# Plain weight parts of a gated layer: made inside the first pair of blocks instead of stored by the first block

### What is the reference?

```python
# attention: kv = k^T v; out = q kv; out / rms(out) * g_norm
# experts:   out[mask] = gate_w[mask] * (relu(x[mask] @ w1[e]) @ w2[e])
def _moe2_ref(x, w_gate, w_val, w_out):      # x 4608x512, w 512x1536, w_out 1536x512
    gate = 1.0 / (1.0 + np.exp(-(x @ w_gate)))
    val = x @ w_val
    return (gate * val @ w_out).astype(np.float32)
```

### What does the change do?

There are two places for mixes, used by pieces in turn; the even one takes the room of `gv3`, which moves onto `gv0`. The first block stores only the mixes. The output weights of the next piece are asked for ahead of the gate and value weights of the piece after it. In the first pair, each group's plain quarters are loaded raw from the weights (`part_raw`), split there into the high and low parts straight into `st`, and stored from `st` to `mixes` for the later pairs; `st` loads only its mixes from DRAM then. The loads of the second pair's tokens (`yin`, whose room `part_raw` uses) move from the first pair's fourth group to its end.

```diff
-    gv = [Place(ew_base + 16384 * n)(f"gv{n}", ...) for n in range(4)]
+    gv = [Place(ew_base + 16384 * (n % 3))(f"gv{n}", ...) for n in range(4)]
+    mix_even = Place(ew_base + 16384 * 3)("mix_even", [128, 2, 4, 2, 2, 128], F32R)
-    mix = high_part("mix", [128, 2, 4, 2, 2, 128], F32R)
+    mix = [mix_even, high_part("mix_odd", [128, 2, 4, 2, 2, 128], F32R)]
+    part_raw = [Place(at_yin + 4096 * n)(f"part_raw{n}", [128, PART // 128, 128], F32) for n in range(RAWS)]
+    part_raw.append(Place(low_part.at)("part_raw_first", [128, PART // 128, 128], F32))
...
+        def part_slot(f):
+            return (f - 1) % RAWS if f > 0 else RAWS
...
-            def store_plain(n):
-                sp.wait_ge(glo_made, 3 * n + 2)
-                for w in range(2):
-                    src = gv[n][:].bitcast(F32).rearrange("p f w s d x -> p f w (s d x)")[:, :, w, 256:1024]
-                    dst = mixes[2 * n:2 * n + 2, :, 768 * w:768 * w + 768].rearrange("f p x -> p f x")
-                    sp.dma_start(dst, src).then_inc(b_out if n < 4 else b_out_late[n - 4], 16)
+            def load_part(f):
+                n = part_slot(f)
+                cols = slice(128 * f, 128 * f + 128)
+                sp.dma_start(part_raw[n][:, 0:2], val_v[:, 2:4, cols]).then_inc(part_in[n], 16)
+                sp.dma_start(part_raw[n][:, 2:6], gate_v[:, :, cols]).then_inc(part_in[n], 16)
+            def store_part(f):
+                sp.wait_ge(part_lo_made, f + 1)
+                sp.dma_start(mixes[f, :, 0:2 * PART], st[f % 2][:, 0:2 * PART].bitcast(F32)).then_inc(part_out[f % 2], 16)
...
             for n in range(PIECES):
-                if n < 4:
-                    store_plain(n)
+                if n + 1 < PIECES:
+                    load_wo(n + 1)
                 if n + 2 < PIECES:
                     load_glu(n + 2)
-                if n + 1 < PIECES:
-                    load_wo(n + 1)
                 if n == 5:
                     mixed(n)
                     load_y(0, n - 4)
+                    sp.wait_ge(glo_made, 3 * PIECES)
+                    load_part(0)
                 store_mixes(n)
                 if n == 4:
                     load_y(0, n - 4)
-                if n >= 4:
-                    store_plain(n)
-            sp.wait_ge(b_out, 16 * 8)
             for n in range(SUPERS * GC):
...
+                if n < GC:
+                    if n % 2 == 0:
+                        for op in range(4):
+                            sp.wait_ge(t_out[n // 2 % 2][op], 16 * (n // 4 + 1))
+                    sp.dma_start(st[n % 2][:, 2 * PART:MIX].bitcast(F32), mixes[f, :, 2 * PART:MIX]).then_inc(st_in[n % 2], 16)
+                    if n == 0:
+                        sp.wait_ge(a_raw, 4)
+                        for m in range(1, RAWS + 1):
+                            load_part(m)
+                    store_part(n)
+                    if 0 < n < GC - RAWS:
+                        load_part(n + RAWS)
+                else:
+                    if n < GC + 2:
+                        for p in range(2):
+                            sp.wait_ge(part_out[p], 16 * (GC // 2))
+                    sp.dma_start(st[n % 2][:].bitcast(F32), mixes[f]).then_inc(st_in[n % 2], 16)
+                more = n // GC if n == GC else n // GC + 1
+                if n == GC or (n > GC and f == 3 and more < SUPERS):
+                    sp.wait_ge(a_raw, 8 * (more - 1) + 4)
                     for t in range(2):
-                        load_y(n // GC + 1, t)
+                        load_y(more, t)
...
+            def high_part_of(f):            # ScalarE
+                if f < 2:
+                    act.wait_ge(pe_gv, 10 + 2 * f)
+                else:
+                    act.wait_ge(pe_p, 7 * (f - 1))
+                    act.wait_ge(part_out[f % 2], 16 * (f // 2))
+                slot = part_slot(f)
+                act.wait_ge(part_in[slot], 32 * ((f - 1) // RAWS + 1) if f > 0 else 32)
+                nc.scalar.copy(st[f % 2][:, 0:PART], part_raw[slot][:].rearrange("p c x -> p (c x)")).then_inc(part_hi_made, 1)
...
                     nc.scalar.copy(z[:], bank_of(f, 0)).then_inc(z_made, 1)
+                    if isinstance(i, int) and i == 0 and f + 1 < GC:
+                        high_part_of(f + 1)
...
+            def low_part_of(f):             # VectorE
+                dve.wait_ge(part_hi_made, f + 1)
+                nc.vector.tensor_tensor(st[f % 2][:, PART:2 * PART], part_raw[part_slot(f)][:].rearrange("p c x -> p (c x)"),
+                                        st[f % 2][:, 0:PART].bitcast(F32), ALU.subtract).then_inc(part_lo_made, 1)
...
                     nc.vector.tensor_tensor(u, u, bank_of(f, 3), ALU.add).then_inc(u4_made, 1)
+                    if isinstance(i, int) and i == 0 and f + 1 < GC:
+                        low_part_of(f + 1)
...
+                    if isinstance(i, int) and i == 0:   # TensorE, ahead of the products
+                        pe.wait_ge(part_lo_made, f + 1)
```

More of the change, by code:

```diff
@@ L67, in moe_program @@
     PIECES = GC // 2
-    MIX = 2 * 768 + 4 * 512
+    PART = 768
+    MIX = 2 * PART + 4 * 512
+    RAWS = 4
     SUPERS = (NB - 1) // 2
@@ L281, in small @@
         return place(name, [128, BLK], F32)
-    gv = [Place(ew_base + 16384 * n)(f"gv{n}", [128, 2, 2, 2, DC, 128], F32R) for n in range(4)]
+    gv = [Place(ew_base + 16384 * (n % 3))(f"gv{n}", [128, 2, 2, 2, DC, 128], F32R) for n in range(4)]
+    mix_even = Place(ew_base + 16384 * 3)("mix_even", [128, 2, 4, 2, 2, 128], F32R)
     high_part = Place(ew_base + UNITS * 2 * 4096)
@@ L298, in moe_program @@
     graw0 = Place(ahead.at)("graw0", [128, 2, DC, 256], F32)
+    at_yin = ahead.at
     yin0 = ahead("yin0", [128, BLK // 32, 128], F32)
@@ L390, in moe_program @@
         t13_made, t24_made, thi_made, tlo_made = (sem(n) for n in ("t13_made", "t24_made", "thi_made", "tlo_made"))
-        b_out, b_out_late, t_out = sem("b_out"), [sem(f"b_out_late{n}") for n in range(2)], [sem(f"t_out{n}") for n in range(4)]
+        t_out = [[sem(f"t_out{p}_{op}") for op in range(4)] for p in range(2)]
+        part_in = [sem(f"part_in{n}") for n in range(RAWS + 1)]
+        part_hi_made, part_lo_made = sem("part_hi_made"), sem("part_lo_made")
+        part_out = [sem(f"part_out{n}") for n in range(2)]
         st_in = [sem(f"st_in{n}") for n in range(2)]
@@ L584, in store_mixes @@
                     sp.dma_start(mixes[2 * n:2 * n + 2, :, at:at + 512].rearrange("f p x -> p f x"),
-                                 mix[:, :, op].bitcast(F32).rearrange("p f w k x -> p f (w k x)")).then_inc(t_out[op], 16)
+                                 mix[n % 2][:, :, op].bitcast(F32).rearrange("p f w k x -> p f (w k x)")).then_inc(t_out[n % 2][op], 16)
             def load_y(i, t):
@@ L615, in _ @@
                     load_y(0, n - 4)
-                if n >= 4:
-                    store_plain(n)
-            sp.wait_ge(b_out, 16 * 8)
             for n in range(SUPERS * GC):
+                f = n % GC
                 if n < 2:
@@ L737, in _ @@
                 for op, (a, b) in enumerate(((quarter(n, 1, 0), quarter(n, 0, 0)), (quarter(n, 1, 1), quarter(n, 1, 0)))):
-                    wait(pool, t_out[op], 16 * n)
-                    nc.gpsimd.tensor_tensor(mix[:, :, op, 1].bitcast(F32), a, b, ALU.subtract).then_inc(t13_made, 1)
+                    wait(pool, t_out[n % 2][op], 16 * (n // 2))
+                    nc.gpsimd.tensor_tensor(mix[n % 2][:, :, op, 1].bitcast(F32), a, b, ALU.subtract).then_inc(t13_made, 1)
             pool.wait_ge(seat_in, 16)
@@ L893, in high @@
                 act.wait_ge(graw_in[n % 2], 32 * (n // 2 + 1))
+                if n == 3:
+                    act.wait_ge(pe_gv, 2)
                 for part in range(2):
@@ L907, in high_mix @@
                         act.wait_ge(t24_made, 2 * n + op - 1)
-                    nc.scalar.copy(mix[:, :, op, 0], mix[:, :, op, 1].bitcast(F32)).then_inc(thi_made, 1)
+                    nc.scalar.copy(mix[n % 2][:, :, op, 0], mix[n % 2][:, :, op, 1].bitcast(F32)).then_inc(thi_made, 1)
+            def high_part_of(f):
[7 more added lines that the diff above has]
+                nc.scalar.copy(st[f % 2][:, 0:PART], part_raw[slot][:].rearrange("p c x -> p (c x)")).then_inc(part_hi_made, 1)
             def high_a(i, idx):
@@ L949, in first_block @@
                             high_a(0, idx)
+                    if f == 10:
+                        high_part_of(0)
             def super_step(i):
@@ L1376, in quarter, with mixed @@
                 return graw[n % 2][:, part, 2 * k:2 * k + 2].rearrange("p d (f x) -> p f d x", f=2)
-            def mixed(op):
-                return mix[:, :, op, 1].bitcast(F32)
+            def mixed(n, op):
+                return mix[n % 2][:, :, op, 1].bitcast(F32)
             def mixes_of(n):
@@ L1383, in mixes_of @@
                     dve.wait_ge(seat_in, 16)
-                wait(dve, t_out[2], 16 * n)
```

(21 more changed lines are left out.)

### Where does the old version spend its time?

How to read it: one execution, slowest core, us unless ns; L and a number is a source line. 1 busy time by engine, 2 the same in 40 slices (tenths; PEclk the granted TensorE clock), 3 DMA queues, 4 the chain that set the end, 5 groups by cost and what they waited for, 6 DMA issues and landing times.

```text
span 1454.7 us, 25145 instructions
## 1 busy us (share of the span) xinstructions
PE 1368.7 (94%) x8290; PEld 1127.6 (78%) x8291; DVE 902.0 (62%) x1491; ACT 437.5 (30%) x744; POOL 297.1 (20%) x352
## 2 busy tenths in 40 slices
PE   4776789999999999998999999999999999999997
PEld 4665678788888888786788888888878888888886
DVE  2577877778578765467855566555655556655551
ACT  3664213222222223244321133212332223322131
POOL 0055354444444443212010010100101001010011
PEclk9897899999999999999999999999999999999999
DMA  9893366767467757399884440844408444044420
GB/s 340 333 365 115 97 198 207 217 206 210 143 202 213 208 171 175 101 340 324 289 239 152 152 170 12 239 152 152 177 7 238 152 152 173 8 181 152 152 80 30
DMA packets 132438, 262.70 MB, mean 181 GB/s; under 512 B 20201, under 2 KB 85737, under 8 KB 126209
## 3 DMA queue, kind: packets, MB, share of 16 engines
q1 hardware_dynamic: 72928, 200.20, 41.0%
q10 hardware_dynamic: 48224, 31.71, 8.2%
q0 software_dynamic: 11200, 29.69, 6.3%
HBM read 179.44 MB, written 51.73 MB: 159 GB/s over the span
## 4 chain that ended last, share of the span: by engine, by line
PE 75%; DVE 9%; DMA 5%; issue 5%; ACT 3%; DVEq 1%; ACTq 1%; SPq 0%; POOLq 0%; POOL 0%
PE ps L1773 31%; PE ps L1753 17%; PE ps L1575 11%; PE ps L1561 10%; PE ps L1743 2%; DMA mixes<-mix 1%; DMA vt<-in_v 1%; DMA wraw<-in_moe_w_out 1%; PE ps L1541 1%; PE ps L1599 1%; DVE ew L1053 1%; PE ps L1785 1%; DVE ssum L1189 1%; DVEq L1318 1%; PE ps L1615 1%
## 5 line engine op out<-in xcount | busy, mean ns | idle before, releaser
L1773 PE MATMUL ps<-a_hi,st 128*128 128x512 f32 x1344 | 421.6, 389 | 1.7 <-issue 1.1
L1773 PEld LDWEIGHTS ps<-a_hi,st 128*128 128x128 f32 x1344 | 252.3, 188 | 55.5 <-issue 1.7
L1773 PE MATMUL ps<-a_lo,st 128*128 128x512 f32 x672 | 261.5, 389 | 0.0
L1753 PE MATMUL ps<-wo,shi 128*128 128x512 f32 x816 | 255.5, 394 | 6.3 <-DVE slo L1438 5.5
L1575 PE MATMUL ps<-ew,hhi 128*128 (+1 forms) x640 | 198.6, 392 | 6.9 <-DVE hlo L1241 6.9
L1561 PE MATMUL ps<-ew,xhi 128*128 (+1 forms) x640 | 199.6, 393 | 3.3 <-DVE xlo L1159 3.3
L1753 PEld LDWEIGHTS ps<-wo,shi 128*128 128x128 f32 x816 | 154.5, 190 | 42.9 <-DVE slo L1438 5.5
L745 POOL DMA_INDIRECT out<-ot,out_tok x36 | 35.9, 998 | 723.8 <-ACT ot L921 718.6
L1753 PE MATMUL ps<-wo,slo 128*128 128x512 f32 x408 | 161.5, 396 | 0.0
L1773 PEld LDWEIGHTS ps<-a_lo,st 128*128 128x128 f32 x672 | 126.2, 188 | 26.2
L1575 PEld LDWEIGHTS ps<-ew,hhi 128*128 128x128 f32 x640 | 120.6, 189 | 33.3 <-issue 8.4
(11 more groups left out here) (242 smaller groups left out, 1810.0 us busy)
## 6 DMA issues: line engine op xcount, KB each, us to landing
st<-mixes SPq DMA_DIRECT2D x48, 1792.0 KB, 7.3
raw<-in_moe_w SPq DMA_DIRECT2D x64, 512.0 KB, 3.8
hq<-h ACTq DMA_DIRECT2D x160, 128.0 KB
mixes<-mix SPq DMA_DIRECT2D x24, 512.0 KB, 8.9
xg<-xs ACTq DMA_DIRECT2D x146, 64.0 KB
kt<-in_k SPq DMA_DIRECT2D x8, 1152.0 KB, 9.0
vt<-in_v SPq DMA_DIRECT2D x8, 1152.0 KB, 11.6
qt<-in_q SPq DMA_DIRECT2D x8, 1152.0 KB, 7.7
```

Source lines behind the costliest of these rows:

```text
L1753: last = mm(ps[:, 4 + m, :], s[:, rows], wo[f // 2][:, w, f % 2], start=(f == 0 and w == 0 and s is shi[slot]), stop=(f == GC - 1 and s is ...
L1773: last = mm(bank_of(f, idx), st[f % 2][:, at:at + 128], x[:, idx, k, :], start=(k == 0 and w == 0 and x is a_hi), stop=(k == 1 and w == 1))
```

### How fast was the old version?

| what | before |
|---|---|
| median of three runs | 1459.74 us (1456.2 to 1465.48) |
| profiled execution | 1456.46 us, span 1454.7 us |
| PE busy | 1368.7 us, 94% of the span |
| VectorE, ScalarE, GpSimd busy | 902.0, 437.5, 297.1 us |
| mean granted TensorE clock | 0.975 |
| read, written in DRAM | 179.44 MB, 51.73 MB |

### What happened to the run time?

New time over old: 0.9942, so faster.

| what | before | after |
|---|---|---|
| median of nine runs | 1459.74 us (1454.31 to 1466.35) | 1450.39 us (1448.68 to 1455.59) |
| ratio after / before | | 0.9942, 95% interval 0.9928 to 0.9956 |
| span of the profiled execution | 1454.7 us | 1451.0 us |
| first gate matmul to the pair's second group of products, in the trace | 120.56 us | 111.43 us |
| from there to the end of the span | 723.7 us | 723.9 us |

The account below looks back on a forecast made before the run. The prediction took TensorE to set the first gated block's pace, except when vector work behind a store holds it up. It summed -8 us of waits and +1 us of new work to -7 us: 1452 us, range 1444 to 1460 us.

Parts of the forecast that it names:

- The ceiling of 9.1 us: First gated block: it runs 107.0 us, undisturbed TensorE groups need 97.9 us, so at most 9.1 us can be won.
- The stall: First gated block, 680 to 700 us: TensorE idle 4.25 us and one output group slowed, together about 7 us.
- 8 us of the 9.1: First gated block: the share of the possible 9.1 us that the change was expected to win back, 8 us.
- Takes this wait away twice over: First gated block: alternating two places and removing 9.4 MB of plain parts each end the wait behind the 9.30 us store.
- the extra: First gated block: asking for the output weights first shortens another wait of the same kind; no size of its own.
- Plain stores that "queue between the mixes": First gated block: 9.4 MB of plain parts queue between the mixes, and taking them out helps remove the store wait.
- The 1 us for the new parts in the block's tail: First block's crowded tail: one of twelve added copies and subtractions may cost 1 us; the other eleven hide.
- The strongest way to the other side, twelve steps late by 2 us: Pair of blocks: late parts or transfers cost 24 us, time near 1476 us; slower by over 1% given 0.07.
- The room that was read in the pair before the change: Pair of blocks: TensorE busy all 20 us, VectorE 12.19, ScalarE 4.36, DMA share 0.48, so eleven added operations should hide.

### Why the time was right and the reason half wrong

**The main cause.** The first gated block was paced by the preparation of the weights, not by TensorE: two pieces took 29.4 us of it (from store to store in the chain of waits) where TensorE needed 25.1 us for the three groups among which VectorE's program places them. Two waits held it, and each alone would have: the load of the output weights, 7.2 us, issued only after the mixes of the piece before (14.75 to 14.9 us a piece when it alone was left), and the store of the mixes, 9.3 us, that had to end before the next mixes (14.55 us a piece when it alone was left); TensorE needs 12.6 us a piece. The change cuts both, and the block fell from 107.0 to 97.86 us, TensorE's own length. This is shown: with the rest of the change in place and only the gate and value weights asked for ahead of the output weights again, the kernel took 0.9988 of the time before (interval 0.9974 to 1.0001), and from the first gate matmul to the pair's second group of products it was 120.53 us, as long as before (120.56 us; 111.43 us with the whole change). With the second place taken back it took 0.9947 (111.69 us), and with the plain stores left in the block 0.9951 (111.51 us), so either of these two parts can be left out, but not both. Each of the three parts alone gave nothing (0.9995 to 1.0018).

**The ceiling of 9.1 us: right.** It came from the rows, the block's 107.0 us less twelve gate groups and eleven output groups at their undisturbed length, 97.9 us. After the change the block took 97.86 us. The stall's idle 4.25 us went, and with it the granted clock's fall behind that idle time (a mean of 0.83 from 680 to 700 us before, 1.00 after): the output group that took 5.49 us at the lower of TensorE's two levels (granted clock 0.50 from 686.56 to 692.05 us, behind the idle time) takes 2.78 us.

**"8 us of the 9.1": sized a little low.** The prediction expected 8 us back. The trace shows all of the 9.1 us; nothing else in the block waited. The 9.35 us of the medians and the 8.5 us of the ratio (6.4 to 10.5 us by its interval) are both this term.

**"Takes this wait away twice over": the step that failed.** By this step the change would cure the block's wait in two ways, by the second place and by the missing plain stores. The prediction read the stall's last link, the 9.30 us store ahead of the idle stretch, as the cause, and the order of the loads as an extra. With these two cures in place and only the output weights not asked for first, the kernel took 1456.9 us, 0.12% less than before with an interval that reaches no change. That the time came out right was luck in this: the change happened to hold the extra, without which both cures are worth nothing that can be measured. The link through the load stood in the same chain of waits, 7.21 us long, 17 us ahead of the store that was read; following the chain round once, instead of to its last transfer, would have shown it.

**Plain stores that "queue between the mixes": half right.** With these stores taken out alone, the store and the load on the chain took 9.61 and 7.38 us, no shorter than before (9.27 and 7.21 us): one wait still released two 512 KB loads, this load and the four stores together, within 4 us. With the output weights asked for first as well, and one place, the medians in the block were 7.4 us for the stores and 5.3 us for the load, against 9.2 and 8.8 us with the output weights first and the plain stores kept; so there the plain stores did stand in the way, and the shorter stores were enough for one place.

**The 1 us for the new parts in the block's tail: wrong, it cost nothing.** From the last output group in the block to the first product after the chain's vector work it was 725.21 - 717.42 = 7.79 us before and 721.34 - 713.55 = 7.79 us after. The lengths were well estimated: groups of instructions of the kernel after, 700 to 860 us (name and shapes, count, busy us and mean ns, idle ahead):

```profile
L1440 DVE TENSOR_TENSOR st<-part_raw,st 128x768 fp32r<-128x768 f32 x11 | 10.5, 951 | 0.0
L946 ACT CAST st<-part_raw 128x768 fp32r<-128x768 f32 x11 | 9.2, 840 | 0.0
```

**The strongest way to the other side, twelve steps late by 2 us: didn't happen.** Table by stretch of the kernel after, two steps of the pair:

```profile
751.00:763.00 12.00, 12.00 (x54) 9.91 (x53) 7.22 (x12) 2.97 (x6) 0.00 (x0) 1.00 0.53 181
763.00:775.00 12.00, 12.00 (x55) 9.92 (x54) 7.17 (x12) 2.99 (x5) 0.00 (x0) 1.00 0.53 183
```

TensorE is busy for all 12 us, with 7.2 us of VectorE's time, 3 us of ScalarE's and half of the transfers' used. The room that was read in the pair before the change was really there.

### What carries over to other kernels?

When work of several engines runs ahead of TensorE in a ring, compare one turn of the ring with what TensorE needs for the work that the program places beside it, and follow the chain of waits round the whole turn: every transfer in it is a candidate, and a second ring of nearly the same length may hide behind the first, so that each cure alone measures as nothing. Where a change has several parts and only their sum pays, try all combinations before one is dropped or praised; here the two-line reordering was indispensable, and either of the two larger parts would have done beside it. A load that doesn't depend on a wait must not be issued behind it in the same queue.

### What did the hardware show that I had not expected?

Taking 9.4 MB out of a stretch in which the transfer engines were 99% busy (DMA share of 640 to 660 us in the kernel before) shortened neither the load nor the store that the chain waited for: the engines went idle in gaps instead. And with two places, the output weights first and the plain stores kept, the share stood at 1.05 to 1.11 from 640 to 700 us and TensorE lost nothing, since in that stretch nothing on its path waited for a transfer. Once the output weights were asked for first, with one place, the same 9.4 MB did count: without them the load's median fell from 8.8 to 5.3 us and the stores' from 9.2 to 7.4 us.

A second one stands in the timeline of the kernel after. VectorE's mix of 512 columns, 0.68 us where GpSimd stood still, took 1.78 us, and the next one 1.60 us, while GpSimd made the next piece's mixes, which two places allow it to do early:

```profile
674.50 1.78 DVE L1428 TENSOR_TENSOR mix_even<-graw,mix_even 128x512 f32<-128x512 f32 x1
676.39 1.60 DVE L1431 TENSOR_TENSOR mix_even<-graw,mix_even 128x512 f32<-128x512 f32 x1
```

and on GpSimd at the same time:

```profile
673.43 4.01 POOL L765 TENSOR_TENSOR mix_odd<-graw 128x512 f32<-128x512 f32 x2 [9.29 <-DMA mixes<-mix_odd]
```

The Trainium skill, "SBUF — State Buffer", section "SBUF: two separate sides", says that the two engines share a port pair, which one instruction holds to its end while the other engine waits, where VectorE's has two inputs in SBUF and GpSimd's reads SBUF. The trace agrees in that both operations grew, by 1.1 and 0.9 us, only while GpSimd's ran. Part of it was there without the second place: in the kernel before, the first mix took 1.38 and 1.39 us where GpSimd's ran into it, with one place and the rest of the change up to 1.59 us, while the next one took 0.69 us in every kernel with one place. So what the second place adds is mainly the growth of the second mix, 0.9 us. It cost no time here, since VectorE had the room.
